# Stacking the high and low parts of the last 64 keys in the attention product, with a new order of calls on every engine

### What is the reference?

```python
scores = q @ k.T / 8 + min(-(cum_q - cum_k), 0)      # cum: running sum of max(s, 0); masked above the diagonal
attn = exp(scores - max) / sum                       # 32 heads, 576 x 576
x = attn @ v                                         # to (4, 576, 512)
gate = sigmoid(5-tap causal convolution of x);  y = (gate * (x @ w_val)) @ w_out
h = relu(y @ w_in);  u, v2 = halves of h;  v2 = normalise(v2)
out = (u * (w_spatial @ v2 + b_spatial)) @ w_out2
```

### What does the change do?

The last key tile's one matmul with `pt_lo` goes. The lower 64 partitions of `pt_hi`'s block for the last query tile and the last key tile now hold the low part of keys 512 to 575, written by a second, 64 x 64 subtraction of VectorE that reads partitions 64 to 127 and writes 0 to 63; the first subtraction leaves that block out and does 4 blocks of 64 columns instead of 5. v's last 64 rows are loaded to both halves of the partitions, so that the one matmul sums high and low. The zeroing of `v_raw` goes, and one load per head is added. Beside it, nearly all places in `ORDER` have new values; of them some are shown, among them all of TensorE's.

```diff
@@ -35,68 +35,68 @@
-COMB_FROM, COMB_PACE = 7.7, 1.133
+COMB_FROM, COMB_PACE = 6.45, 1.111
...
-ORDER = {'pe': {'scores': [-1.0, -1.0, 0.4, 0.4, 1.25],
-        'turn': [1.75, 1.75, 3.65, 3.65, 5.25],
-        'turn_sums': 6.2,
+ORDER = {'pe': {'scores': [-0.8, -0.8, 0.25, 0.25, 1.2],
+        'turn': [0.95, 1.1, 3.15, 3.15, 5.0],
+        'turn_sums': 5.95,
         'pv_first': 5.7,
-        'pv_second': -7.25,
-        'pv_rest': -8.7,
-        'mm': {'val': [0.05], 'v': [0.2, 0.3], 'u': [0.85], 'spatial': [0.75], 'out': [1.05]}},
+        'pv_second': 2.85,
+        'pv_rest': -10.95,
+        'mm': {'val': [-0.25], 'v': [-0.45, 0.65], 'u': [0.65], 'spatial': [0.65], 'out': [0.7]}},
...
- 'sp': {'load_qk': -10.45,
-        'place_qk': -5.5,
-        'first_place_qk': -5.45,
-        'load_v': -2.05,
-        'store_sums': 6.55,
-        'spread_sums': 8.55,
+ 'sp': {'load_qk': -6.9,
+        'place_qk': -2.75,
+        'first_place_qk': -3.65,
+        'load_v': 0.55,
+        'store_sums': 9.5,
+        'spread_sums': 11.4,
...
@@ -231,6 +231,7 @@
         turned_done = sem("turned_done")
         pt_hi_done = sem("pt_hi_done")
         pt_lo_done = sem("pt_lo_done")
+        last_lo_done = sem("last_lo_done")
         pv_first_done = sem("pv_first_done")
         pv_done = sem("pv_done")
         o_low_copied = sem("o_low_copied")
@@ -263,7 +264,6 @@
         s_loaded = sem("s_loaded")
         zeroed = sem("zeroed")
         row_sets = sem("row_sets")
-        v_zeroed = sem("v_zeroed")
         pool_sets = sem("pool_sets")
         scan_step = sem("scan_step")
         cum_split = sem("cum_split")
@@ -565,11 +565,12 @@
                 sp.dma_start(words(k1[p][D:D + 2, :]), cum_dram[g]).then_inc(copied[p], 16)
 
             def load_v(g):
-                sp.wait_ge(v_zeroed, 1)
                 wait(sp, v_lo_done, g)
                 sp.dma_start(v_raw[:, 0:FULL, :], heads_v[g][0:FULL * P, :].rearrange("(t p) d -> p t d", p=P)) \
                     .then_inc(v_loaded, 16)
-                sp.dma_start(v_raw[LAST:P, FULL, :], heads_v[g][FULL * P:S, :]).then_inc(v_loaded, 16)
+                for half in range(2):
+                    sp.dma_start(v_raw[half * LAST:(half + 1) * LAST, FULL, :], heads_v[g][FULL * P:S, :]) \
+                        .then_inc(v_loaded, 16)
 
             def store_sums(g):
                 sp.wait_ge(r_copied, g + 1)
@@ -598,7 +599,6 @@
         @block.gpsimd
         def _(pool):
             def setup():
-                pool.memset(v_raw[:, FULL, :], 0.0).then_inc(v_zeroed, 1)
                 pool.memset(ident[:], 0.0).then_inc(pool_sets, 1)
                 pool.memset(mask_b[:], 0.0).then_inc(pool_sets, 1)
                 pool.memset(power[:], -0.5).then_inc(pool_sets, 1)
@@ -701,7 +701,7 @@
                     act.activation(k1[0][0:D, :], raw_hi[D:2 * D, :].bitcast(F32), ACT.Copy).then_inc(placed_first, 1)
 
             def split_v(g):
-                act.wait_ge(v_loaded, 32 * (g + 1))
+                act.wait_ge(v_loaded, 48 * (g + 1))
                 wait(act, pv_done, g - 1)
                 act.activation(v_hl[g % 2][:, :, 0:D], v_raw[:, :, :], ACT.Copy).then_inc(v_hi_done, 1)
 
@@ -863,8 +863,16 @@
 
             def turn(g, i):
                 dve.wait_ge(pt_hi_done, NT * g + i + 1)
-                dve.tensor_tensor(pt_view(pt_lo, i), turned_view((g + i) % 2, i), pt_view(pt_hi, i).bitcast(F32),
-                                  ALU.subtract).then_inc(pt_lo_done, 1)
+                bank = (g + i) % 2
+                if i < NT - 1:
+                    dve.tensor_tensor(pt_view(pt_lo, i), turned_view(bank, i), pt_view(pt_hi, i).bitcast(F32),
+                                      ALU.subtract).then_inc(pt_lo_done, 1)
+                else:
+                    dve.tensor_tensor(pt_view(pt_lo, i)[:, 1:NT, :], turned_view(bank, i)[:, 1:NT, :],
+                                      pt_view(pt_hi, i)[:, 1:NT, :].bitcast(F32), ALU.subtract).then_inc(last_lo_done, 1)
+                    at = late_at(i) + P * (i - 2)
+                    dve.tensor_tensor(pt_hi[0:LAST, at:at + LAST], turned[LAST:P, bank, 0:LAST],
+                                      pt_hi[LAST:P, at:at + LAST].bitcast(F32), ALU.subtract).then_inc(pt_lo_done, 1)
 
             def combine(g):
                 h = g % H
@@ -1001,10 +1009,10 @@
                 for j in tiles:
                     lo, hi = (0, QA) if first else [(QA, S), (QA, S), (QA, S), (QA + D, S), (FULL * P, S)][j]
                     at = PT_B + QA * j + lo if first else late_at(j) + lo - QA
-                    for t in (pt_hi, pt_lo):
+                    for t in (pt_hi, pt_lo) if j < FULL else (pt_hi,):
                         ins = pe.matmul(attn_o[:, O_OFF + lo:O_OFF + hi], v_hl[g % 2][:, j, :],
                                         t[:, at:at + hi - lo], start=(j == 0 and t is pt_hi),
-                                        stop=(j == stop and t is pt_lo))
+                                        stop=(j == stop and (t is pt_lo or j == FULL)))
                 return ins
 
             def pv_first(g):
@@ -1016,6 +1024,7 @@
                 pv_part(g, (0, 1), True, 1).then_inc(pv_first_done, 1)
 
             def pv_second(g):
+                pe.wait_ge(last_lo_done, g + 1)
                 pe.wait_ge(pt_lo_done, NT * (g + 1))
                 pv_part(g, (0, 1), False, NT - 1)
```

More of the change, by code:

```diff
@@ new lines @@
+        'pv_second': 2.85,
+        'pv_rest': -10.95,
+        'mm': {'val': [-0.25], 'v': [-0.45, 0.65], 'u': [0.65], 'spatial': [0.65], 'out': [0.7]}},
+ 'dve': {'scores': [-1.2, -1.2, -0.25, -0.25, 0.9],
+         'turn': [1.35, 1.35, 3.7, 4.7, 4.7],
+         'invert_sums': 4.5,
+         'combine': 8.35,
+         'evict': {'val': 0.0, 'spatial': 0.35},
+         'split': {'val': 2.6, 'v': 5.65, 'spatial': 3.25},
+         'stats': 1.9,
+         'norm': 4.05,
+         'x_lo': [0.3, 0.3, 0.3, 4.7],
+         'taps': [-12.0, -12.0, -12.0, -9.2, -9.2, -9.2, -9.2, -8.2, -7.45, -6.9, -2.75, -2.75, -2.75, 2.1, 3.2, 4.55,
+                  5.85, 5.85, 7.25, 7.25],
+         'first_taps': [-16.95, -12.55, -12.55, -8.1, -7.6, -4.25, -4.25, 1.5, 1.5, 1.5, 4.45, 5.55, 5.55, 5.55, 5.55,
+                        6.6, 6.6, 6.6, 7.35, 7.35],
+         'weights_lo': [-2.75, -2.75, -2.75, 1.85, 4.65, 4.65, 8.55, 8.55, 8.55, 12.25, 16.45, 16.45, 22.65, 22.65,
+                        22.65, 22.65, 23.3, 48.7, 48.7, 52.3, 52.3, 52.45, 52.45, 59.55, 62.9],
+         'comb_evict': 2.6,
+         'bias_rows': -0.05},
@@ new lines @@
+ 'act': {'exp': [2.05, 2.05, 2.8, 2.8, 4.1],
+         'turn': [2.85, 2.85, 4.5, 6.25, 6.55],
+         'copy_low': 9.1,
+         'split_qk': -4.6,
+         'first_split_qk': 1.15,
+         'split_v': 1.8,
+         'first_split_v': 3.55,
+         'x_hi': [2.05, 2.05, 2.75, 5.7],
+         'tanh': [-4.0, 7.6, 10.0, 10.0],
+         'evict': {'v': 2.65, 'u': 2.35, 'out': 2.35},
+         'split': {'val': 3.5, 'v': 7.15, 'spatial': 3.65},
+         'weights_hi': [-20.9, -14.85, 1.35, 2.75, 3.4, 3.4, 3.4, 5.25, 5.25, 5.25, 16.65, 16.65, 16.65, 18.05, 22.2,
+                        23.25, 48.25, 48.35, 48.35, 50.35, 53.5, 53.5, 56.95, 60.1, 60.1],
+         'comb_evict': 2.0,
+         'bias_rows': 2.5,
+         'keep_sums': 7.65,
+         'guard_sums': 4.25},
@@ new lines @@
+ 'pool': {'split_qk': -3.85,
+          'first_split_qk': -17.25,
+          'split_v': 2.6,
+          'first_split_v': -18.55,
+          'divide': 9.85,
+          'stats': 3.25,
+          'split': {'val': 2.75, 'v': 6.4, 'spatial': 5.85},
+          'weights_lo': [-5.15, -5.15, 2.4, 7.2, 10.65, 10.65, 10.65, 10.65, 18.6, 18.6, 18.6, 22.3, 22.3, 22.3, 22.3,
+                         26.25, 46.15, 49.6, 49.85, 57.05, 57.05, 57.05, 57.05, 61.1, 61.1]},
+ 'sp': {'load_qk': -6.9,
[4 more added lines that the diff above has]
+        'spread_sums': 11.4,
+        'evict': {'out': 5.95},
+        'load_weights': [-19.8, -1.7, -1.7, -1.7, -1.7, -1.7, 7.05, 7.75, 11.95, 14.85, 14.85, 18.8, 42.45, 42.45,
+                         42.45, 51.25, 51.25, 51.25, 51.25, 56.1, 59.1],
+        'load_bias': -2.5,
+        'bias_rows': 2.5}}
```

### What does the profiler show before the change?

One profiled execution on the slowest core, in us unless ns is written; L12 is line 12 of the kernel. 1 busy time (PEld: TensorE's weight loads), 2 busy tenths in 40 slices (PEclk: granted clock), 3 DMA queues, 4 the chain that ended last, 5 costly groups with the idle time before them and its releaser, 6 DMA issues.

```text
span 507.4 us, 10129 instructions
## 1 busy us (share of the span) xinstructions
PE 477.6 (94%) x3280; PEld 441.2 (87%) x3280; DVE 347.5 (68%) x825; ACT 333.9 (66%) x884; POOL 240.1 (47%) x239
## 2 busy tenths in 40 slices
PE   2599889869999999999999999999999999999997
PEld 1487777669988999999889999999889999998997
DVE  6777788978768697666577696676587786456140
ACT  4889778957977757766586756776687475333322
POOL 4566565363698435345767254335766242104000
PEclk9999999959999999999999999999999999999999
DMA  6665545733634322453333322543333201200002
GB/s 200 208 164 156 136 108 137 197 95 98 178 85 105 90 70 78 131 141 93 86 98 93 94 73 66 147 118 97 85 104 96 65 9 48 70 2 2 0 1 94
DMA packets 46566, 49.73 MB, mean 98 GB/s; under 512 B 24817, under 2 KB 29073, under 8 KB 46514
## 3 DMA queue, kind: packets, MB, share of 16 engines
q1 hardware_dynamic: 46514, 49.09, 35.5%
HBM read 25.82 MB, written 4.95 MB: 61 GB/s over the span
## 4 chain that ended last, share of the span: by engine, by line
PE 83%; DVE 9%; issue 3%; ACT 1%; SPq 1%; DMA 1%; POOL 1%; DVEq 0%; POOLq 0%
PE mix L1037 43%; PE attn_o L1005 9%; PE turned L996 9%; PE score L978 5%; PE score L1037 4%; PE attn_o L1037 4%; PE score L979 4%; DVE u_t L894 2%; DVE prob L857 2%; PE score L985 1%; PE score L986 1%; DVE u_t L891 1%; DVE pt_lo L866 1%; DVE act_b L396 1%; PE mix L1110 1%
## 5 line engine op out<-in xcount | busy, mean ns | idle before, releaser
L723 ACT ACTIVATE pt_hi<-turned 128x128 fp32r<-128x128 f32 (+4 forms) x160 | 65.9, 433 | 75.7 <-PE turned L996 75.3
L866 DVE TENSOR_TENSOR pt_lo<-turned,pt_hi 128x128 fp32r<-128x128 f32 (+4 forms) x160 | 74.2, 479 | 48.3 <-ACT pt_hi L723 47.3
L714 ACT ACTIVATE prob<-prob,neg_max 128x128 f32<-128x128 f32 (+4 forms) x160 | 95.2, 600 | 15.8 <-DVE neg_max L857 14.8
L857 DVE CUSTOM_DVE_ANT_0 prob<-score,mask_b 128x128 f32<-128x128 f32 (+4 forms) x159 | 80.5, 534 | 27.3 <-PE score L986 21.9
L996 PE MATMUL turned<-ident,prob 128*128 128x128 f32 (+1 forms) x480 | 64.4, 265 | 15.4 <-DVE pt_lo L866 13.3
L996 PEld LDWEIGHTS turned<-ident,prob 128*128 128x128 f32 (+1 forms) x480 | 51.7, 143 | 29.1 <-issue 23.7
L617 POOL TENSOR_TENSOR q<-raw,raw_hi 64x576 fp32r<-64x576 f32 x31 | 44.6, 1440 | 60.0 <-ACT raw_hi L693 60.0
L1005 PE MATMUL attn_o<-pt_hi,v_hl 128*128 128x256 f32 (+2 forms) x224 | 62.8, 300 | 0.7 <-DVE pt_lo L866 0.7
L433 POOL TENSOR_TENSOR act_b<-u_t,act_b 128x288 fp32r<-128x288 f32 x48 | 39.8, 838 | 47.8 <-ACT act_b L793 41.0
L1005 PE MATMUL attn_o<-pt_lo,v_hl 128*128 128x256 f32 (+2 forms) x224 | 58.9, 299 | 0.0
L978 PE MATMUL score<-k,q 68*128 68x256 f32 (+2 forms) x128 | 47.5, 380 | 10.8 <-DMA k<-k 10.0
(11 more groups left out here) (159 smaller groups left out, 981.9 us busy)
## 6 DMA issues: line engine op xcount, KB each, us to landing
q<-raw_hi SPq DMA_DIRECT2D x62, 144.0 KB
k<-raw_hi SPq DMA_DIRECT2D x62, 144.0 KB
r_bc<-r_dram SPq DMA_DIRECT2D x32, 144.0 KB, 2.9
out<-work SPq DMA_DIRECT2D x32, 144.0 KB, 1.8
raw<-in_q SPq DMA_DIRECT2D x31, 144.0 KB, 2.7
raw<-in_k SPq DMA_DIRECT2D x31, 144.0 KB, 2.8
v_raw<-in_v SPq DMA_DIRECT2D x32, 128.0 KB, 2.2
u_t<-in_moe_w_in SPq DMA_DIRECT2D x7, 256.0 KB, 2.9
```

The lines of the kernel that those rows point to most:

```text
L714: act.activation(prob_view(i), prob_view(i), ACT.Exp, bias=neg_max[p][0:rows[i], i:i + 1], scale=-1.0, accum_out=row_sum[p][0:rows[i], i:i ...
L723: act.activation(pt_view(pt_hi, i), turned_view((g + i) % 2, i), ACT.Copy).then_inc(pt_hi_done, 1)
L857: dve.tensor_tensor_reduce(prob_view(i), score_view(g, i), mask_b[0:rows[i], at:at + width[i]], -SCALE, -LEAST, ALU.add, ALU.min, neg_max[ ...
L866: dve.tensor_tensor(pt_view(pt_lo, i), turned_view((g + i) % 2, i), pt_view(pt_hi, i).bitcast(F32), ALU.subtract).then_inc(pt_lo_done, 1)
```

### What were the times without the change?

| what | value |
|---|---|
| time, median of 3 runs | 508.65 us |
| the profiled execution's own time | 509.35 us |
| its span in the trace | 507.4 us |
| TensorE (PE) busy | 477.6 us, 94%, 3280 matmuls |
| weight loads (PEld) | 441.2 us, 87% |
| VectorE (DVE) busy | 347.5 us, 68% |
| ScalarE (ACT) busy | 333.9 us, 66% |
| GpSimd (POOL) busy | 240.1 us, 47% |
| chain that ended last | PE 83%, DVE 9%, issue 3% |

### What did the forecast say?

TensorE was taken to bound the kernel from about 110 us on, waits between engines before. Matmul, VectorE and load sum to about 1.5 us less, new places 1 to 3 us more off: 505.8 us, range 501.5 to 509.5.

### What happened to the run time?

Change in run time: -0.37%.

The changed kernel takes 507.29 us (median of 20 runs) where the kernel before took 510.04 us beside it (20 runs). The ratio is 0.9963, with a 95% interval of 0.9948 to 0.9978: 0.37% faster, about 1.9 us. The kernel before was measured several times, on several chips, at 508.6 to 510.0 us, so a ratio says more here than a time. The profiled execution took 508.50 us, with a span of 506.7 us.

The account below looks back on a forecast made before the run.

Parts of the forecast that it names:

- the band within 0.5%: Whole kernel: time within 0.5% of before, chance 0.34; faster by over 0.5% had 0.54, slower by over 0.5% 0.12.
- The load of v: Extra load of v's last rows: moves few bytes, DMA share 0.37 in the middle, so no time was counted for it.
- the prediction's sum for the change without the new order: Whole kernel: matmul saving, VectorE's added work and the extra load together, about 1.5 us less.
- What TensorE saves: One 64-column matmul less per head: 0.03 to 0.11 us, estimate 0.08; 1.8 us over 22 heads, 2.6 over all.
- What VectorE pays: Two subtractions per head: 0.12 us more, 3.8 in all, hidden where TensorE is full; about 0.8 lost in first 110 us.
- What the order gives: First 110 us: places fitted to the new work take 1 to 3 us of idle TensorE; full stretch gains only by the matmul.
- The feared other side: First heads: new places lengthen a wait by more than the matmul gives, 511 us; slower by over 0.5% had chance 0.12.

### Why the prediction had the side right and the size too large

The main cause of the outcome: the change takes a matmul out of each head, which is worth 0.48%, and adds a DMA of 16 KB to each head, which costs 0.42% in the new order and 0.48% when added alone. The two nearly cancel, and what is left, 0.37%, is little more than the 0.22% that the new order gives by itself. The runs that show it:

| kernel | ratio to before | 95% interval |
|---|---|---|
| the matmul left out, nothing else | 0.9952 | 0.9930 to 0.9973 |
| the extra load alone | 1.0048 | 1.0030 to 1.0066 |
| VectorE's last step in two parts, alone | 1.0013 | 0.9991 to 1.0034 |
| matmul left out and VectorE's step in two | 0.9958 | 0.9935 to 0.9981 |
| the new order alone | 0.9978 | 0.9958 to 0.9997 |
| everything but the new order | 1.0028 | 1.0010 to 1.0045 |
| everything but the extra load | 0.9921 | 0.9903 to 0.9940 |
| the whole change | 0.9963 | 0.9948 to 0.9978 |

**The time.** The prediction said 505.8 us from a start of 508.65, 0.56% faster, with better than even chances for over 0.5%. The kernel is 0.37% faster, with 0.22% to 0.52% as the interval. So it fell most likely in the band within 0.5%, which had a chance of 0.34. The 507.29 us lie within the range of 501.5 to 509.5.

**The load of v: this step failed.** The prediction put the extra load of v's last 64 rows at nothing, since it moves few bytes and the DMA engines had a share of only 0.37 in the middle. With the load added alone the kernel took 2.4 us more, 0.48%. So the prediction's sum for the change without the new order, 1.5 us less, turned round: everything but the new order took 1.4 us more. Neither the bytes nor the share told the price. SyncE issues the load, in the same queue as the loads and placings of q and k and the spreading of the sums, and one more issue holds that queue for 0.55 us. The chain that ended last passes through this queue and a load of k once between 40 and 130 us in the kernel before, and twice with the extra load. In the first 130 us GpSimd's waits ahead of its four divisions by the sums grew from 21.1 to 23.4 us, and ScalarE's waits for q and k from 3.0 to 7.0, while the transfers of q, k and the sums landed as fast as before. That the price is this queue's is read from these waits and not shown by a run. The Trainium skill, DMA: Bandwidth & Descriptors, section Issuing engines are not separate DMA queues, says that DMAs issued from different engines run on the same 16 DMA engines, and that issuing them from several only saves the time to initiate them, "which is usually small relative to the DMA itself". The issue is shorter here too (about 0.5 us, against 2.1 us to landing), but by these waits it was the issue that counted. That another engine's queue would have taken the load for less was not tried.

**What TensorE saves: right in kind, undersized.** The prediction read from starts that the pair of 64-column matmuls took 0.14 us, 0.03 and 0.11, and took 0.08 per head as the saving. In the kernel after, the one that is left takes 0.03 us to the next start, so 0.11 us is saved, and with the matmul left out alone the heads from 12 to 31 gain 0.127 us each, 2.41 us in 19 heads. Over all it is 2.4 us, within the forecast 1.8 to 2.6. In the trace of the kernel before, the loads of the fixed operand start at 263.06 us for the second matmul of the pair and at 263.17 for the matmul behind it, so the 0.11 is the spacing of these loads, and not the 64 columns that pass, for which the first of the pair took 0.03 us (timeline of PEld: start, length, instruction):

```profile
263.06 0.19 PEld L1005 LDWEIGHTS attn_o<-pt_lo,v_hl 128*128 128x128 f32 x1
263.17 0.14 PEld L985 LDWEIGHTS score<-k,q 68*64 68x64 f32 x1
```

The Trainium skill, TensorE: Matmul & The Clock Gate, section LDWEIGHTS, gives such a load as its columns divided by 1.2, in ns, whatever the rows; for 128 columns that is an estimate of 107 ns, and the trace agrees with its 0.11 us.

**What VectorE pays: a little more than forecast, and nearly hidden.** The prediction had 0.12 us per head; it is 0.16 (0.65 us for two steps instead of 0.49 for one). Where TensorE is full it was to hide: of some 3 us in the 19 heads from 12 to 31, the traces show 0.3 us. Over the whole kernel the prediction expected about 0.8 us on the path. With the step in two parts alone the ratio was 1.0013 with an interval from 0.9991, and on top of the missing matmul it took 0.06%. Between nothing and 1 us the whole stays unresolved.

**What the order gives: the term held, but not only where it was put.** The prediction gave it 1 to 3 us, all in the first 110 us, and said that the full stretch couldn't gain from it. One matmul of each head, which turns the head's sums, marks how far the kernel has come; TensorE is full from about the twelfth on. Alone it gives 1.1 us. Of this, 0.57 us come between head 12 and head 31. There TensorE was nearly full but not quite: 0.25 us idle, and 0.7 us in which weight loads waited for VectorE; both are gone with the new order alone. On top of the rest of the change the order gives more: 1.0028 without it and 0.9963 with it, 0.65% or 3.3 us, against 0.22% on the kernel before. In the traces 2.56 us of that lie between head 12 and head 31 (264.16 us with the old order, 261.60 with the new). With the old order and the whole of the rest, TensorE is idle there for 1.17 us and its weight loads wait 2.2 us for VectorE; without the extra load it is idle for 0.18 us. So the step that put the order's gain in the first 110 us alone failed too: about half of it lies behind them when the order is alone, and more on top of the rest of the change, where it also keeps the load from costing time in the full stretch. How the extra load of v comes to lengthen the waits for VectorE is open.

**The sum.** Step by step: the new order gives 0.9978, with matmul and subtractions added 0.9921, with the load added 0.9963. Without the load the prediction's 0.56% would have been too small a gain, not too large. The feared other side, new places that lengthen a wait in the first heads, did not come: with the new places alone the kernel is faster, and at head 12 it was 1.99 us ahead in its profiled execution (one that was 1.2 us below its median).

### What carries over to other kernels?

Count an added DMA as an instruction of the engine that issues it, at the length of its neighbours in that engine's queue (0.4 to 0.6 us here), and ask whether the chain of waits runs through that queue in some stage; bytes and the share of the DMA engines did not show this here. What it costs depends on what else is in the kernel: 0.42% with the new order, 0.48% alone, 0.70% with the rest of the change in the old order, with overlapping intervals. A small matmul costs what passes from its start to the start of the next, the load of the next fixed operand included, and taking it away saved all of that here, 0.11 us of 0.11. When a change mixes a gain at the full stage with a cost at the opening, follow one event from head to head in both traces: the differences show where each is paid, as far as they are larger than what separates two executions of one kernel, and the parts are then priced one by one.

### What was not expected of the hardware?

A transfer of 16 KB per head that no instruction reads cost 2.4 us of 509, over 32 heads and in effect within the first 12 of them. The issue of a transfer on SyncE is not of one length: mostly it took 0.4 to 0.6 us, and now and then 1 to 2 us, with the extra load and without it: 1.05 and 1.72 us in the first 130 us of the kernel before, 1.79 with the load added, 2.05 in the changed kernel without the load. Why, the traces don't say.
